# Attention feeding four experts on one core: another chunking of the tokens, spare q and k tiles for the first chunk, and a new instruction order

## The chip, the cores and the metric

One core of one Trainium2 chip runs the whole kernel. The metric is device time in microseconds (us) of one execution, the median of several. Engines are named as in the profile: PE is TensorE's matmuls, PEld its weight loads, DVE is VectorE, ACT is ScalarE, POOL is GpSimd, SP is SyncE, which here only issues DMAs. SPq and ACTq are the DMA queues that SP and ACT issue to.

## The reference, cut to what matters

```python
# q, k, v: [4, 8, 576, 64] f32; tau 0.02; w1 [4, 512, 1024]; w2 [4, 1024, 512]; domain_probs [2304, 4]
scores = scale * q @ k.T
thresh = max(scores, -1) - tau
scores = where(scores >= thresh, scores, -1e9)
attn = exp(scores - max(scores, -1))
x = (attn / (sum(attn, -1) + 1e-9)) @ v         # heads side by side: [2304, 512]
p = domain_probs / (sum(domain_probs, -1) + 1e-9)
for e in range(4):
    out += p[:, e:e + 1] * (relu(x @ w1[e]) @ w2[e])
```

There are 32 heads of 576 queries, and 2304 tokens that pass through all four experts.

## The kernel before

**Number format.** An f32 operand is split into a high part (rounded to fp32r by an ACT copy, names in `_hi`) and a low part (the rest, names in `_lo`, made by POOL or DVE). A product is then hi*hi + lo*hi + hi*lo: three matmuls of one pass each.

**Chunks.** The experts work on chunks of tokens (`CHUNKS`): 384, 512, 384, 512, 512. For a chunk of n tokens each expert has 8 "up" groups of 12 matmuls with n moving columns (L848 to L850), and n/128 "down" groups of 24 matmuls with 512 moving columns (L863 to L865). `col_parts` keeps n in one piece up to 512 and halves it above. Groups alternate between the two banks of `e_ps`: group g+2 may start only when ACT has read group g (`h_hi`, L940) and DVE has made the low part (`h_lo`, L1042) or accumulated into `acc` (L1055, L1059). An expert has 16 pieces of weights of 128x512, staged by SP (L709), copied by ACT (`w_hi`, L950) and split by POOL (`w_lo`, L760) or DVE (L1036), in a ring of 14.

**Attention.** Heads go in pairs, one "turn" each. A unit is 128 rows of a pair: four or eight score matmuls with 288 columns into two slots (L782, L783), row maximum (DVE L991), exp (ACT L904), mask and row sum (DVE L1002), reciprocal (DVE L1007, L1009), scaling (POOL L748), five transposes (PE L794), and then the product with v. The 24 units of the first chunk (`LONE`, `solid`) run before any expert work, with an f32 product with v (L806). The other 120 units are spread among the expert matmuls of the chunk before theirs, with a split product (L821, L823). When they are used up, the rest is expert work alone. `VISITS` says which rows of which batch belong to which chunk: before, 24 units for chunk 0, 32 run during chunk 0, 52 during chunk 1, 36 during chunk 2, none later.

**Loads of q and k.** Each turn has one pair of `q_raw` loads (L671) and one of `k_raw` (L679) into the same single tile each. The next turn's load waits until the low part of this turn has been made (`q_lo` on DVE L972, `k_lo` on POOL L733, turn 0's on DVE L977). `v32_load` (L687, L689) waits for the product with v of two turns before. The same SP queue carries the weights and the stores.

**Order.** Every engine walks one list, `ORDER`. `timeline()` gives each step a due time from the constants `ALONE`, `AMONG` and `PLAN`; `settle()` replays the steps on five engines with the durations of `takes()`, and an engine takes the ready step that is due first. The list sets only who comes before whom. At run time every step waits on semaphores, and an engine does not pass a waiting step.

Of the kernel before, what the change touches and what calls it, by code (L numbers as in the profile page):

```python
# [5 lines left out]
F32 = mybir.dt.float32  # L6
# [5 lines left out]
P = 128  # L12
# [26 lines left out]
VISITS = ((0, 0, 0, 384, (0, 0, 0, 0)),  # L39
# [3 lines left out]
PT_COLS = 768  # L43
# [160 lines left out]
def ups_through(t, f):  # L204
# [6 lines left out]

ALONE = dict(load=-9.58, q_hi=6.24, q_lo=16.9, k_hi=3.19, k_lo=-5.05, v_hi=7.8, v_lo=-7.05, max=7.48, thr=16.58,
             exp=9.73, mask=14.89, eps=11.82, rec=0.41, norm=25.81, tr=-3.84, phi=12.87, plo=8.73, pv=18.85,
             xo=23.42, xs=7.11, x_hi=0.71, x_lo=7.48)
AMONG = dict(load=-9.73, q_hi=2.13, q_lo=6.73, k_hi=-6.56, k_lo=-8.85, v_hi=-5.72, v_lo=7.39, max=-2.85, thr=-2.6,
             exp=8.58, mask=2.91, eps=-2.89, rec=7.65, norm=-1.63, tr=10.81, phi=8.04, plo=-0.34, pv=12.11, xo=4.75,
             xs=15.23, x_hi=9.65, x_lo=8.74)
PLAN = dict(first=3.59, period=2.76, experts=17.92, end=13.35, weights=35.63, weight=8.82, prob=19.0)

# [117 lines left out]
PASSES = 0.1  # L337
SLACK = 0.4

# [23 lines left out]
def follows(name, x, half=2):  # L363
# [100 lines left out]
def settle(steps):  # L464
# [28 lines left out]
    def release(step):  # L493
        for s in then.get(step, ()):
            awaits[s] -= 1
            if awaits[s] == 0 and step[1:] != ("slack",) and ENGINE[s[0]] == "PE" and ENGINE[step[0]] != "PE":
                awaits[s] = 1
                then[s, "slack"] = [s]
                landing.append((now + SLACK, len(order), (s, "slack")))
            elif awaits[s] == 0:  # L500
                can[ENGINE[s[0]]].append(s)
# [24 lines left out]
def build(nc, qT, kT, v, tau, dp, w1, w2, out):  # L526
    ctx = ExitStack()
    with ctx:
# [27 lines left out]

        with nc.sbuf_tensor("solid", [P, FT, PAD], F32) as solid, nc.sbuf_tensor("p2", [P, PAD], F32) as p2:
# [3 lines left out]
        acc = sb("acc", [P, WIDEST // P, D])  # L561
        ident = sb("ident", [P, P])
# [22 lines left out]
        def head(turn):  # L585
            pair = PAIRS[turn // 2]
            return pair.b * H + 2 * pair.k + turn % 2

        def q_cols(turn):

            n = PAIRS[turn // 2].n
            return slice(HD, HD + n) if turn % 2 else slice(SEQ - n, SEQ)

        def pt_cols(u):
# [19 lines left out]
        s_dp = sem("s_dp")  # L614
        s_q_ld = sem("s_q_ld")
        s_k_ld = sem("s_k_ld")
        s_v_ld = sem("s_v_ld")
# [37 lines left out]
        ZEROS = 6  # L655
        TURNS32 = 2 * SOLID_PAIRS

        @block.sync
        def _(sp):
            sp.dma_start(tau_col[:, 0:1], tau.to_broadcast([P, 1])).then_inc(s_tau_ld, 16)  # L660
            for half in range(2):
                sp.dma_start(q_raw[half * HD:(half + 1) * HD, 0:PAIRS[0].n], qT[0][:, 0:PAIRS[0].n]).then_inc(s_q_ld, 16)
            for name, x in ORDER:
                if name == "q_load":
                    turn, = x
                    pair = PAIRS[turn // 2]
                    if turn == 0:
                        continue
                    sp.wait_ge(s_qlo, turn)
                    for half in range(2):  # L670
                        sp.dma_start(q_raw[half * HD:(half + 1) * HD, 0:pair.n],  # L671
                                     qT[head(turn)][:, pair.q0:pair.q0 + pair.n]).then_inc(s_q_ld, 16)
                elif name == "k_load":
                    turn, = x
                    if turn == 0:
                        continue
                    sp.wait_ge(s_klo, turn)
                    for half in range(2):
                        sp.dma_start(k_raw[half * HD:(half + 1) * HD, :], kT[head(turn)]).then_inc(s_k_ld, 16)  # L679
                elif name == "v32_load":  # L680
# [19 lines left out]
                elif name == "w_load":  # L700
                    m, = x
                    e, i = m // PIECES % E, m % PIECES
                    if m >= STAGES:
                        if lo_on_dve(m - STAGES):
                            sp.wait_ge(s_wv, lo_counts(m - STAGES)[1])
                        else:
                            sp.wait_ge(s_wl, lo_counts(m - STAGES)[0])
                    src = w1[e, i] if i < FT else w2[e, i - FT]
                    sp.dma_start(stage[:, m % STAGES, :], src).then_inc(s_w_ld[m % STAGES], 16)  # L709
                elif name == "store":  # L710
                    g, = x
                    sp.wait_ge(s_acc, g.index + 1)
                    first = CHUNKS[g.c][2] + g.j * P
                    sp.dma_start(out[first:first + P, :], acc[:, g.j, :]).then_inc(s_out, 16)
            sp.wait_ge(s_out, 16 * TT)

        @block.gpsimd
        def _(pool):
# [151 lines left out]
        def _(act):  # L870
            run, copy = nc.scalar.activation, ACT.Copy
            for half in range(2):
                nc.scalar.dma_start(k_raw[half * HD:(half + 1) * HD, :], kT[0]).then_inc(s_k_ld, 16)
            nc.scalar.dma_start(dp_in, dp).then_inc(s_dp_ld, 16)
            act.wait_ge(s_ident, 2)
            run(warm, ident[:, 0:1], ACT.Exp)
            for name, x in ORDER:
                if name == "q_hi":
                    turn, = x
                    n = PAIRS[turn // 2].n  # L880
                    if turn == 0:
                        act.wait_ge(s_tau, 5)
                    act.wait_ge(s_q_ld, (turn + 1) * 32)
                    if turn >= 2:
                        act.wait_ge(s_s, last_unit(turn - 2) + 1)
                    run(q_hl[turn % 2][:, q_cols(turn)], q_raw[:, 0:n], copy, scale=tau_col[:, 3:4]).then_inc(s_qhi, 1)
                elif name == "k_hi":
                    turn, = x
                    act.wait_ge(s_k_ld, (turn + 1) * 32)
                    if turn >= 2:  # L890
                        act.wait_ge(s_s, last_unit(turn - 2) + 1)
                    run(k_hh[turn % 2][:], k_raw[:], copy).then_inc(s_khi, 1)
                elif name == "v_hi":
# [59 lines left out]
        def _(dve):  # L953
# [12 lines left out]
            for name, x in ORDER:  # L966
                if name == "q_lo":
                    turn, = x
                    n = PAIRS[turn // 2].n
                    dve.wait_ge(s_qhi, turn + 1)  # L970
                    lo = q_hl[turn % 2][HD:P, q_cols(turn)]
                    ve.scalar_tensor_tensor(out=lo, in0=q_raw[HD:P, 0:n], scalar=tau_col[HD:P, 3:4],  # L972
                                            in1=lo.bitcast(F32), op0=ALU.mult, op1=ALU.subtract).then_inc(s_qlo, 1)
                elif name == "k_lo_dve":
                    turn, = x
                    dve.wait_ge(s_khi, turn + 1)
                    ve.tensor_tensor(k_ll[turn % 2][:], k_raw[:], k_hh[turn % 2][:], ALU.subtract).then_inc(s_klo, 1)  # L977
                elif name == "prob":
# [66 lines left out]
                elif name == "acc":  # L1045
                    g, = x
                    tile = CHUNKS[g.c][2] // P + g.j
                    weight = prob[:, g.e, tile:tile + 1]
                    dve.wait_ge(s_dn, g.index + 1)
                    if g.e == 0:  # L1050
                        if g.index == 0:
                            dve.wait_ge(s_dp, 3 + E)
                        if g.c:
                            dve.wait_ge(s_out, CHUNKS[g.c][2] // P * 16)
                        ve.tensor_scalar(acc[:, g.j, :], e_ps[:, g.bank, :], weight, None, ALU.mult  # L1055
                                         ).then_inc(s_acc, 1)
# [26 lines left out]
```

## Time and profile before

| | |
|---|---|
| median of 3 runs | 1091.63 us (1090.91 to 1091.88) |
| the profiled execution | 1088.7 us, span 1086.7 us |
| PE busy | 1061.0 us, 98% of the span |
| DVE busy | 674.6 us, 62% |
| POOL busy | 629.0 us, 58% |
| ACT busy | 562.2 us, 52% |
| DMA | 121.08 MB, mean 111 GB/s |

The span runs from the first to the last instruction. A matmul's own duration in the trace is longer than the distance to the next one's start, since matmuls overlap; the distance between starts is what a matmul costs the engine.

### The profile page before, as it was taken

What the parts mean: (1) busy time and instruction counts of PE and PEld (TensorE: products, weight loads), DVE (VectorE), ACT (ScalarE), POOL (GpSimd) and SP (SyncE); (2) the same over time, 40 slices, a digit from 0 to 9 for tenths busy, and PEclk for the clock granted to TensorE, in tenths of its full rate; (3) what the DMA queues carried; (4) which work ended last, traced back from release to release, by engine and by line L of the source; (5) the groups of instructions that cost most, each with busy time, mean ns of one, the idle gap of its engine ahead of it and who ended that gap; (6) DMA issues with size and microseconds to landing.
All of it is one profiled execution on the core that took longest, in us unless ns stands there. A gap on an engine that the chain in (4) does not pass through costs nothing.

```text
span 1086.7 us, 17018 instructions
## 1 busy us (share of the span) xinstructions
PE 1061.0 (98%) x5752; PEld 931.5 (86%) x5752; DVE 674.6 (62%) x1505; ACT 562.2 (52%) x990; POOL 629.0 (58%) x659
## 2 busy tenths in 40 slices
PE   5899999999999999999999999999999999999998
PEld 5789899899888888888899999988888888888887
DVE  6988788787887788777777878752122133343331
ACT  6776566666766647566475656644233232242330
POOL 6756576767886748667486867656444342232220
PEclk9999999999999999999999999999999999999999
DMA  6534344445544424223333433333333244233311
GB/s 163 155 111 123 87 123 133 131 128 156 148 148 120 137 57 121 92 85 115 103 124 111 127 115 116 90 100 123 94 110 88 72 123 136 87 107 97 107 58 39
DMA packets 96788, 121.08 MB, mean 111 GB/s; under 512 B 41152, under 2 KB 45248, under 8 KB 96704
## 3 DMA queue, kind: packets, MB, share of 16 engines
q1 hardware_dynamic: 96400, 119.68, 37.0%
q8 instruction: 47, 0.77, 0.3%
q10 hardware_dynamic: 304, 0.33, 0.1%
q14 instruction: 37, 0.30, 0.1%
HBM read 115.25 MB, written 4.72 MB: 110 GB/s over the span
## 4 chain that ended last, share of the span: by engine, by line
PE 92%; DVE 4%; issue 1%; ACT 1%; POOL 1%; DMA 1%; SPq 0%; ACTq 0%; DVEq 0%
PE e_ps L863 12%; PE e_ps L865 12%; PE e_ps L864 12%; PE e_ps L848 12%; PE e_ps L850 12%; PE e_ps L849 12%; PE t_ps L794 6%; PE s_ps L782 3%; PE x_ps L821 3%; PE s_ps L783 3%; PE x_ps L823 3%; PE x_ps L806 1%; DVE p L1002 1%; DVE small L991 1%; DVE q_hl L972 0%
## 5 line engine op out<-in xcount | busy, mean ns | idle before, releaser
L760 POOL TENSOR_TENSOR w_lo<-stage,w_hi 128x512 fp32r<-128x512 f32 x272 | 355.8, 1319 | 275.6 <-ACT w_hi L950 275.3
L950 ACT ACTIVATE w_hi<-stage 128x512 fp32r<-128x512 f32 x320 | 194.1, 625 | 177.3 <-PE e_ps L865 120.6
L848 PE MATMUL e_ps<-x_hi,w_hi 128*128 128x512 f32 (+1 forms) x640 | 241.3, 377 | 0.2 <-DVE h_lo L1042 0.2
L850 PE MATMUL e_ps<-x_hi,w_lo 128*128 128x512 f32 (+1 forms) x640 | 236.2, 369 | 0.0
L849 PE MATMUL e_ps<-x_lo,w_hi 128*128 128x512 f32 (+1 forms) x640 | 235.8, 368 | 0.0
L863 PE MATMUL e_ps<-w_hi,h_hi 128*128 128x512 f32 x576 | 229.8, 399 | 0.0
L865 PE MATMUL e_ps<-w_hi,h_lo 128*128 128x512 f32 x576 | 225.2, 391 | 0.0
L864 PE MATMUL e_ps<-w_lo,h_hi 128*128 128x512 f32 x576 | 224.8, 390 | 0.0
L1042 DVE SCALAR_TENSOR_TENSOR h_lo<-e_ps,h_hi 128x512 fp32r<-128x512 f32 (+1 forms) x160 | 101.8, 636 | 127.1 <-ACT h_hi L940 125.1
L940 ACT ACTIVATE h_hi<-e_ps 128x512 fp32r<-128x512 f32 (+1 forms) x160 | 88.6, 554 | 118.0 <-PE e_ps L850 117.2
L904 ACT ACTIVATE p<-s_ps,small 128x576 f32<-128x576 f32 x132 | 97.4, 738 | 73.2 <-DVE small L991 72.7
L850 PEld LDWEIGHTS e_ps<-x_hi,w_lo 128*128 128x128 f32 x640 | 120.1, 188 | 15.6
L848 PEld LDWEIGHTS e_ps<-x_hi,w_hi 128*128 128x128 f32 x640 | 120.3, 188 | 13.7 <-DVE h_lo L1042 0.4
L849 PEld LDWEIGHTS e_ps<-x_lo,w_hi 128*128 128x128 f32 x640 | 120.4, 188 | 13.3
L865 PEld LDWEIGHTS e_ps<-w_hi,h_lo 128*128 128x128 f32 x576 | 108.1, 188 | 23.8
L864 PEld LDWEIGHTS e_ps<-w_lo,h_hi 128*128 128x128 f32 x576 | 108.4, 188 | 18.6
L1002 DVE SCALAR_TENSOR_TENSOR p<-s_ps,small,p 128x576 f32<-128x576 f32 x132 | 107.7, 816 | 26.4 <-ACT p L904 22.9
L863 PEld LDWEIGHTS e_ps<-w_hi,h_hi 128*128 128x128 f32 x576 | 108.3, 188 | 18.5
L748 POOL TENSOR_SCALAR p<-p,small 128x576 f32<-128x576 f32 x144 | 110.6, 769 | 22.9 <-DVE small L1009 11.5
L991 DVE TENSOR_REDUCE small<-s_ps 128x1 f32<-128x576 f32 x132 | 99.7, 756 | 34.2 <-PE s_ps L783 32.6
L915 ACT ACTIVATE pt_hi<-t_ps 128x640 fp32r<-128x640 f32 x120 | 84.4, 703 | 53.5 <-PE t_ps L794 52.2
L1059 DVE SCALAR_TENSOR_TENSOR acc<-e_ps,prob,acc 128x512 f32<-128x512 f32 x54 | 40.5, 750 | 111.2 <-PE e_ps L865 110.8
(64 smaller groups left out, 1465.0 us busy)
## 6 DMA issues: line engine op xcount, KB each, us to landing
stage<-w SPq DMA_DIRECT2D x320, 256.0 KB, 2.9
k_raw<-kT SPq DMA_DIRECT2D x94, 144.0 KB, 2.8
v_raw<-v SPq DMA_DIRECT2D x40, 128.0 KB, 2.2
out<-acc SPq DMA_DIRECT2D x18, 256.0 KB, 2.0
q_raw<-qT SPq DMA_DIRECT2D x32, 144.0 KB, 2.9
q_raw<-qT SPq DMA_DIRECT2D x16, 96.0 KB, 2.6
v_raw<-v SPq DMA_DIRECT2D x80, 16.0 KB, 2.1
q_raw<-qT SPq DMA_DIRECT2D x16, 80.0 KB, 2.4
```

Source lines behind the costliest of these rows:

```text
L748: gp.tensor_scalar(tile, tile, col(total, u), 1.0, ALU.mult, ALU.mult).then_inc(s_norm, 1)
L760: gp.tensor_tensor(w_lo[:, m % RING, :], stage[:, m % STAGES, :], w_hi[:, m % RING, :], ALU.subtract).then_inc(s_wl, 1)
L848: mm(ps[:, 0:n], w_hi[:, piece, tile], x_hi[:, k, cols], start=k == 0, stop=False)
L849: mm(ps[:, 0:n], w_hi[:, piece, tile], x_lo[:, k, cols], start=False, stop=False)
L850: op = mm(ps[:, 0:n], w_lo[:, piece, tile], x_hi[:, k, cols], start=False, stop=k == KT - 1)
L863: mm(ps, h_hi[:, f, tile], w_hi[:, piece, :], start=f == 0, stop=False)
L864: mm(ps, h_hi[:, f, tile], w_lo[:, piece, :], start=False, stop=False)
L865: op = mm(ps, h_lo[:, f, tile], w_hi[:, piece, :], start=False, stop=f == FT - 1)
L950: run(w_hi[:, m % RING, :], stage[:, m % STAGES, :], copy).then_inc(s_wh, 1)
L991: ve.tensor_reduce(col(neg_m, u), s_slot(u), AX.XY, ALU.max, negate=True).then_inc(s_max, 1)
L1002: ve.scalar_tensor_tensor(out=tile, in0=s_slot(u), scalar=col(thr, u), in1=tile, op0=ALU.is_ge, op1=ALU.mult, accum_out=col(total, u)).the ...
L1042: ve.scalar_tensor_tensor(out=h_lo[:, g.j, c0:c0 + n], in0=e_ps[:, g.bank, 0:n], scalar=0.0, in1=h_hi[:, g.j, c0:c0 + n], op0=ALU.max, op1 ...
```

## The change

Three things, in one diff: the chunks become 384, 384, 384, 512 and 640 tokens (with `x_hi` and `x_lo` narrower, `h_hi` and `h_lo` wider, and the fifth tile of `acc` put into `x_sum`); the first eight turns alternate between two `q_raw` and two `k_raw` tiles; and the constants of the order are new, with a slack for each kind of step in place of one for all that wait for PE.

With the new `VISITS` 24 units belong to chunk 0, 24 run during chunk 0, 24 during chunk 1, 36 during chunk 2, 36 during chunk 3. The 640 tokens of the last chunk go in two halves of 320 columns.

```diff
-X_COLS = 1408
-X_FIRST = 128
+X_COLS = 1152
+X_FIRST = 0
 CHUNKS = tuple((n, (X_FIRST + first) % X_COLS, first)
-               for n, first in ((384, 0), (512, 384), (384, 896), (512, 1280), (512, 1792)))
-WIDEST = 512
+               for n, first in ((384, 0), (384, 384), (384, 768), (512, 1152), (640, 1664)))
+WIDEST = 640
 VISITS = ((0, 0, 0, 384, (0, 0, 0, 0)),
-          (1, 0, 384, 192, (0, 384, 0, 384)), (1, 1, 0, 320, (0, 0, 0, 0)),
-          (2, 1, 320, 256, (0, 512, 256, 0)), (2, 2, 0, 576, (0, 384, 0, 384)),
-          (3, 3, 0, 576, (0, 384, 0, 384)))
+          (1, 0, 384, 192, (0, 384, 0, 384)), (1, 1, 0, 192, (0, 384, 0, 384)),
+          (2, 1, 192, 384, (0, 0, 0, 0)),
+          (3, 2, 0, 576, (0, 384, 0, 384)),
+          (4, 3, 0, 576, (0, 384, 0, 384)))
...
-PLAN = dict(first=3.59, period=2.76, experts=17.92, end=13.35, weights=35.63, weight=8.82, prob=19.0)
+PLAN = dict(first=8.09, period=2.59, experts=13.93, end=12.09, weights=31.47, weight=8.78, prob=13.78)
...
-SLACK = 0.4
+SLACK = dict(s=0.31, tr=0.4, pv=0.75, pv32=1.38, up=0.42, down=-0.01, q_load=0.5, k_load=0.49, v32_load=3.06,
+             v_load=1.47, w_load=2.68, store=2.83, p_out=-0.18, p_in=6.71)
...
     if name == "k_load":
-        return [(k_low(x - 1), x - 1)] if x else []
-    if name in ("q_load", "v_load"):
+        return [(k_low(raw_before(x)), raw_before(x))] if raw_before(x) >= 0 else []
+    if name == "q_load":
+        return [("q_lo", raw_before(x))] if raw_before(x) >= 0 else []
+    if name == "v_load":
...
+def raw_before(turn):
+    return turn - 2 if turn <= 2 * SOLID_PAIRS else turn - 1
...
+        def q_in(turn):
+            return (q_raw2 if turn < TURNS32 and turn % 2 else q_raw)[:, 0:PAIRS[turn // 2].n]
+        def k_in(turn):
+            return k_raw2 if turn < TURNS32 and turn % 2 else k_raw
...
-                    sp.wait_ge(s_qlo, turn)
+                    if raw_before(turn) >= 0:
+                        sp.wait_ge(s_qlo, raw_before(turn) + 1)
...
-                    sp.wait_ge(s_klo, turn)
+                    if raw_before(turn) >= 0:
+                        sp.wait_ge(s_klo, raw_before(turn) + 1)
```

The constants of `ALONE` and `AMONG` all change too. The load semaphores become one for even and one for odd turns, and POOL's `k_lo` of turn 1 waits for that of turn 0.

## Rows read from the trace of the kernel before

**Rows 1.** The page: busy us (share of the span) xinstructions.

```profile
PE 1061.0 (98%) x5752; PEld 931.5 (86%) x5752; DVE 674.6 (62%) x1505; ACT 562.2 (52%) x990; POOL 629.0 (58%) x659
```

**Rows 2.** Windows by stage: length, busy us (x instructions) of each engine, clock, DMA.

```profile
0.00:7.82 7.82, 0.00 (x0) 0.03 (x1) 1.97 (x7) 3.30 (x5) 2.23 (x12) 1.00 0.62 141
7.82:83.00 75.18, 64.01 (x477) 59.38 (x478) 67.11 (x179) 54.04 (x90) 51.55 (x49) 1.00 0.49 141
83.00:534.00 451.00, 447.78 (x2557) 398.18 (x2556) 360.87 (x836) 280.36 (x499) 313.96 (x353) 1.00 0.41 119
534.00:723.00 189.00, 188.77 (x1128) 175.66 (x1127) 144.17 (x351) 117.15 (x206) 139.63 (x153) 1.00 0.36 108
723.00:1086.70 363.70, 360.43 (x1597) 298.29 (x1595) 100.49 (x135) 107.34 (x190) 121.67 (x93) 1.00 0.32 97
```

**Rows 3.** PE's longest wait after the first: total us, times, longest.

```profile
PE s_ps L782 <- DVE p L1002: 6.0, 6, 1.7
```

**Rows 4.** Timeline around 30 us: start, us, what, idle before and releaser.

```profile
26.57 1.23 SPq L671 DMA_DIRECT2D q_raw<-qT  x2
...
29.79 0.61 ACT L886 ACTIVATE q_hl<-q_raw,small 128x384 fp32r<-128x384 f32 x1 [0.69 <-DMA q_raw<-qT]
...
31.14 0.74 PE L794 MATMUL t_ps<-ident,p 128*128 128x128 f32 x5 [1.51 <-ACT solid L911]
...
31.66 0.82 DVE L1002 SCALAR_TENSOR_TENSOR p<-e_ps,small,p 128x576 f32<-128x576 f32 x1 [0.54 <-ACT p L904]
```

**Rows 5.** Timeline of the end of the first stage, DVE and PE.

```profile
76.60 0.82 DVE L1002 SCALAR_TENSOR_TENSOR p<-s_ps,small,p 128x576 f32<-128x576 f32 x1 [0.91 <-ACT p L904]
...
79.07 0.76 DVE L991 TENSOR_REDUCE small<-s_ps 128x1 f32<-128x576 f32 x1 [1.25 <-PE s_ps L783]
...
80.19 1.32 DVE L972 SCALAR_TENSOR_TENSOR q_hl<-q_raw,small,q_hl 64x192 fp32r<-64x192 f32 x1
...
82.43 0.40 PE L782 MATMUL s_ps<-k_hh,q_hl 128*128 128x288 f32 x1 [1.73 <-DVE p L1002]
```

**Rows 6.** PE timeline, ends of four unbroken runs: 10, 16, 7 and 21 steps.

```profile
304.14 0.39 PE L849 MATMUL e_ps<-x_lo,w_hi 128*128 128x512 f32 x1
...
306.43 0.40 PE L850 MATMUL e_ps<-x_hi,w_lo 128*128 128x512 f32 x1
...
609.12 0.34 PE L849 MATMUL e_ps<-x_lo,w_hi 128*128 128x384 f32 x1
...
611.92 0.34 PE L850 MATMUL e_ps<-x_hi,w_lo 128*128 128x384 f32 x1
...
652.34 0.31 PE L823 MATMUL x_ps<-pt_lo,v_hl 128*128 128x320 f32 x1
...
653.36 0.31 PE L821 MATMUL x_ps<-pt_hi,v_hl 128*128 128x320 f32 x1
...
911.23 0.39 PE L848 MATMUL e_ps<-x_hi,w_hi 128*128 128x512 f32 x1
...
915.99 0.39 PE L848 MATMUL e_ps<-x_hi,w_hi 128*128 128x512 f32 x1
```

**Rows 7.** Groups by shape: the product with v at four widths (busy us, mean ns).

```profile
L821 PE MATMUL x_ps<-pt_hi,v_hl 128*128 128x320 f32 x80 | 23.8, 310 | 1.3 <-DVE pt_hi L1019 1.3
L821 PE MATMUL x_ps<-pt_hi,v_hl 128*128 128x256 f32 x80 | 19.9, 283 | 0.0
L821 PE MATMUL x_ps<-pt_hi,v_hl 128*128 128x192 f32 x80 | 18.5, 272 | 0.2 <-DVE pt_hi L1019 0.2
L821 PE MATMUL x_ps<-pt_hi,v_hl 128*128 128x384 f32 x40 | 13.4, 335 | 0.0
```

**Rows 8.** Timeline, expert work alone: ACT and DVE behind an up group.

```profile
909.45 2.20 ACT L950 ACTIVATE w_hi<-stage 128x512 fp32r<-128x512 f32 x4 [11.86 <-PE e_ps L865]
912.11 0.60 ACT L940 ACTIVATE h_hi<-e_ps 128x512 fp32r<-128x512 f32 x1 [0.46 <-PE e_ps L850]
...
912.74 0.69 DVE L1042 SCALAR_TENSOR_TENSOR h_lo<-e_ps,h_hi 128x512 fp32r<-128x512 f32 x1 [0.22 <-ACT h_hi L940]
```

More of the change, by code:

```diff
@@ L206, in ups_through @@
     return (UPS_TO[t - 1] if t else 0) + (f + 1) * len(col_parts(CHUNKS[t // E][0]))
[L212 to L217, printed above, removed]
-PLAN = dict(first=3.59, period=2.76, experts=17.92, end=13.35, weights=35.63, weight=8.82, prob=19.0)
+ALONE = dict(load=-2.08, q_hi=10.62, q_lo=16.34, k_hi=-0.65, k_lo=-8.21, v_hi=11.52, v_lo=-5.83, max=2.99, thr=7.62,
+             exp=-3.17, mask=9.76, eps=11.78, rec=2.4, norm=10.47, tr=-10.67, phi=15.15, plo=20.1, pv=23.54,
+             xo=20.47, xs=8.18, x_hi=-5.45, x_lo=8.37)
+AMONG = dict(load=-2.61, q_hi=3.67, q_lo=4.68, k_hi=-9.95, k_lo=-10.32, v_hi=2.32, v_lo=10.17, max=-10.08,
+             thr=-10.31, exp=6.29, mask=0.54, eps=-19.54, rec=-0.22, norm=5.46, tr=10.98, phi=9.41, plo=1.95,
+             pv=12.89, xo=1.76, xs=13.26, x_hi=3.9, x_lo=-5.4)
+PLAN = dict(first=8.09, period=2.59, experts=13.93, end=12.09, weights=31.47, weight=8.78, prob=13.78)
 def halves_of(u):
@@ L495, in release @@
             awaits[s] -= 1
-            if awaits[s] == 0 and step[1:] != ("slack",) and ENGINE[s[0]] == "PE" and ENGINE[step[0]] != "PE":
+            slack = SLACK.get(s[0])
+            if awaits[s] == 0 and step[1:] != ("slack",) and slack and ENGINE[step[0]] != ENGINE[s[0]]:
                 awaits[s] = 1
                 then[s, "slack"] = [s]
-                landing.append((now + SLACK, len(order), (s, "slack")))
+                landing.append((now + slack, len(order), (s, "slack")))
             elif awaits[s] == 0:
@@ L570, in build @@
         e_ps = ctx.enter_context(nc.psum_tensor("e_ps", [P, 2, 512], F32))
+        TURNS32 = 2 * SOLID_PAIRS
         def halves(ap):
@@ L614, in build @@
         s_dp = sem("s_dp")
-        s_q_ld = sem("s_q_ld")
-        s_k_ld = sem("s_k_ld")
+        s_q_ld = [sem(f"s_q_ld{i}") for i in range(2)]
+        s_k_ld = [sem(f"s_k_ld{i}") for i in range(2)]
         s_v_ld = sem("s_v_ld")
@@ L661, in _ @@
             for half in range(2):
-                sp.dma_start(q_raw[half * HD:(half + 1) * HD, 0:PAIRS[0].n], qT[0][:, 0:PAIRS[0].n]).then_inc(s_q_ld, 16)
+                sp.dma_start(q_in(0)[half * HD:(half + 1) * HD, :], qT[0][:, 0:PAIRS[0].n]).then_inc(s_q_ld[0], 16)
             for name, x in ORDER:
@@ L668, in _ @@
                         continue
-                    sp.wait_ge(s_qlo, turn)
+                    if raw_before(turn) >= 0:
+                        sp.wait_ge(s_qlo, raw_before(turn) + 1)
                     for half in range(2):
-                        sp.dma_start(q_raw[half * HD:(half + 1) * HD, 0:pair.n],
-                                     qT[head(turn)][:, pair.q0:pair.q0 + pair.n]).then_inc(s_q_ld, 16)
+                        sp.dma_start(q_in(turn)[half * HD:(half + 1) * HD, :],
+                                     qT[head(turn)][:, pair.q0:pair.q0 + pair.n]).then_inc(s_q_ld[turn % 2], 16)
                 elif name == "k_load":
@@ L676, in _ @@
                         continue
-                    sp.wait_ge(s_klo, turn)
+                    if raw_before(turn) >= 0:
+                        sp.wait_ge(s_klo, raw_before(turn) + 1)
                     for half in range(2):
-                        sp.dma_start(k_raw[half * HD:(half + 1) * HD, :], kT[head(turn)]).then_inc(s_k_ld, 16)
+                        sp.dma_start(k_in(turn)[half * HD:(half + 1) * HD, :], kT[head(turn)]
+                                     ).then_inc(s_k_ld[turn % 2], 16)
                 elif name == "v32_load":
@@ L713, in _ @@
                     first = CHUNKS[g.c][2] + g.j * P
-                    sp.dma_start(out[first:first + P, :], acc[:, g.j, :]).then_inc(s_out, 16)
+                    sp.dma_start(out[first:first + P, :], acc_tile(g.j)).then_inc(s_out, 16)
             sp.wait_ge(s_out, 16 * TT)
@@ L879, in _ @@
                     turn, = x
-                    n = PAIRS[turn // 2].n
                     if turn == 0:
                         act.wait_ge(s_tau, 5)
-                    act.wait_ge(s_q_ld, (turn + 1) * 32)
+                    act.wait_ge(s_q_ld[turn % 2], (turn // 2 + 1) * 32)
                     if turn >= 2:
                         act.wait_ge(s_s, last_unit(turn - 2) + 1)
-                    run(q_hl[turn % 2][:, q_cols(turn)], q_raw[:, 0:n], copy, scale=tau_col[:, 3:4]).then_inc(s_qhi, 1)
+                    run(q_hl[turn % 2][:, q_cols(turn)], q_in(turn), copy, scale=tau_col[:, 3:4]).then_inc(s_qhi, 1)
                 elif name == "k_hi":
                     turn, = x
-                    act.wait_ge(s_k_ld, (turn + 1) * 32)
+                    act.wait_ge(s_k_ld[turn % 2], (turn // 2 + 1) * 32)
                     if turn >= 2:
                         act.wait_ge(s_s, last_unit(turn - 2) + 1)
-                    run(k_hh[turn % 2][:], k_raw[:], copy).then_inc(s_khi, 1)
+                    run(k_hh[turn % 2][:], k_in(turn)[:], copy).then_inc(s_khi, 1)
                 elif name == "v_hi":
@@ L968, in _ @@
                     turn, = x
-                    n = PAIRS[turn // 2].n
                     dve.wait_ge(s_qhi, turn + 1)
                     lo = q_hl[turn % 2][HD:P, q_cols(turn)]
-                    ve.scalar_tensor_tensor(out=lo, in0=q_raw[HD:P, 0:n], scalar=tau_col[HD:P, 3:4],
+                    ve.scalar_tensor_tensor(out=lo, in0=q_in(turn)[HD:P, :], scalar=tau_col[HD:P, 3:4],
                                             in1=lo.bitcast(F32), op0=ALU.mult, op1=ALU.subtract).then_inc(s_qlo, 1)
@@ L1054, in _ @@
                             dve.wait_ge(s_out, CHUNKS[g.c][2] // P * 16)
-                        ve.tensor_scalar(acc[:, g.j, :], e_ps[:, g.bank, :], weight, None, ALU.mult
+                        ve.tensor_scalar(acc_tile(g.j), e_ps[:, g.bank, :], weight, None, ALU.mult
                                          ).then_inc(s_acc, 1)
@@ L1058, in _ @@
                         dve.wait_ge(s_acc, g.index + 1 - CHUNKS[g.c][0] // P)
-                        ve.scalar_tensor_tensor(out=acc[:, g.j, :], in0=e_ps[:, g.bank, :], scalar=weight,
-                                                in1=acc[:, g.j, :], op0=ALU.mult, op1=ALU.add).then_inc(s_acc, 1)
+                        ve.scalar_tensor_tensor(out=acc_tile(g.j), in0=e_ps[:, g.bank, :], scalar=weight,
+                                                in1=acc_tile(g.j), op0=ALU.mult, op1=ALU.add).then_inc(s_acc, 1)
 def kernel(q, k, v, tau, moe_domain_probs, moe_w1, moe_w2):
```

16 lines of the change are left out of this document (10 added, 6 removed).

## The prediction

> **What bounds the kernel now.** I read the busy time first: PE is busy 98% of the span, no other engine above 62% [rows 1]. So a change pays in two ways only: fewer or cheaper matmuls, or less idle PE. The windows by stage say where PE idles; the granted clock is 1.00 in all of them, the 2.4 GHz level [rows 2]. Length minus PE busy gives 7.8 us before the first matmul (loads and splits of turn 0, which the change leaves alone), 11.2 us in the first stage (75.18 - 64.01), 3.2 us up to 534 us, 0.2 us up to 723 us, and 3.3 us at the end, after the last matmul (accumulate, store). The end stays too. What better loads and a better order can win back at most is therefore 11.2 + 3.2 + 0.2 = 14.6 us. PE's list of waits names the sort of stall: the next unit's scores wait for the mask that frees a score slot, 6.0 us in six waits [rows 3].
>
> In the first stage the second bound is close: DVE is busy 67.1 of 75.2 us [rows 2], so it idles only 8.1 us, some 1.4 of them before the first row maximum can exist. ACT (54.0) and POOL (51.6) have room.
>
> **Part 1, the chunks.** This is matmul work, and every term is a count times a distance between starts. The distances: 384 columns 175 ns (2.80 us over 16 steps), 320 columns 146 ns (1.02 over 7), 512 columns 229 ns amid attention (2.29 over 10) and 227 ns in expert work alone (4.76 over 21) [rows 6]. The 320-column rows are of the product with v, another operand but the same engine and the same two-operand form; a line through 384 (175) and 512 (227) gives 149 ns, so 146 to 149.
>
> Up groups: 4 experts x 8 groups x 12 = 384 matmuls for each chunk, twice that where the chunk is halved. Before: two chunks of 384 (768 x 0.175 = 134.4), chunk 1 (384 x 0.229 = 87.9), chunks 3 and 4 alone (768 x 0.227 = 174.3), together 396.6 us. After: three chunks of 384 (1152 x 0.175 = 201.6), one of 512, now amid attention (87.9), one of 640 (768 x 0.146 = 112.1), together 401.6 us. The columns are the same; 384 more matmuls each bring a fixed part. **+5.0 us** (+7.3 with 149 ns).
>
> Down groups: 1728 matmuls of 512 columns in both. Ten of the 18 token tiles ran amid attention, now thirteen do: 3 x 96 x 2 ns = **+0.6 us**.
>
> Product with v: `VISITS` and `Part` give 56 parts of nine matmuls and 15,360 columns in both. 16, 16, 16 and 8 parts of 192, 256, 320 and 384 become 24, 8, 8 and 16. Durations differ between shapes as distances do, and a narrow part saves less than a wide one costs: 272 + 335 - 283 - 310 = 14 ns [rows 7], times 8 x 9 = **+1.0 us**. Score matmuls (640), transposes (720) and the f32 product (240) keep count and shape. The narrow `x_hi` and `x_lo` remove the wrapped copies on ACT and POOL, which are idle there: nothing.
>
> Matmul work is thus up by **6.6 us**, bounds 5 to 9.
>
> The Trainium skill (TensorE: Matmul & The Clock Gate, the section on the clock gate) gives a warm matmul as N / 2.4 GHz plus about 2.5 ns. By that the 384 extra matmuls would cost an estimated 1.0 us in place of 5.0. Here the trace disagrees: it would give 216 ns for 512 columns, the rows have 227 in the cleanest stretch [rows 6]. The sum stays with the rows.
>
> What the chunks do to the other engines: the stretch during chunk 1 had 52 units and now has 24, chunk 0 has 24 for 32, chunk 2 keeps 36, and 36 go into chunk 3, which had none. Fewer units per us in the stretch where most of the later stalls are (3.2 us before 534 us, against 0.2 after, where 36 units share a 384 chunk [rows 2]). That last row is also the proof that the new density is bearable: it is the densest that the new kernel has. I take 2 of the 3.4 us as won, bounds 3.4 won and 3 lost, by a reshuffle that puts one stall of 1 to 1.7 us, the size seen in rows 3, at two new places.
>
> **Part 2, the second q and k tiles.** The stall that they aim at is there once in clear form. SP issues a `q_raw` load at 26.57 us, only after the low part of the turn before; it lands near 29.8, where ACT stands before `q_hi`; the copy out of the transposes stands behind it in ACT's queue, so the next transposes wait 1.51 us; but the mask on DVE behind it is late by 0.54 us only [rows 4]. The load can now be issued a whole turn earlier, and that wait goes. What is late next is DVE: PE's gaps of the first stage are mostly DVE's pace, and what counts is DVE's idle time. I take 0.8 us for this part, bounds 0 and the 1.5 us of PE's wait in those rows. No cost stands against it: the DMAs are as many, and SP has gaps; POOL's added wait for turn 0's low part is on a step that DVE finished long before.
>
> **Part 3, the order.** At the end of the first stage DVE idles 0.91 and 1.25 us, then runs a 1.32 us `q_lo` of a later turn, and PE waits 1.73 us before the stage ends [rows 5]. The new `PLAN` makes the LONE period 2.59 for 2.76 and starts the experts sooner, so I expect part of this back: 1.7 us, bounds 5 won (all of DVE's idle time left after part 2) and 1 lost. An estimate, since what the replay decides is not to be read from the trace.
>
> **The sum.** 6.6 - 2.0 - 0.8 - 1.7 = +2.1 us. One more cost is in the last chunk. A group of 320 columns is over in 12 x 0.146 = 1.75 us instead of 2.72. In the run of rows 6 that holds a group's border, the next group begins three steps after 911.23, at 911.91. `h_hi` starts 0.20 us later and `h_lo` is over at 912.74 + 0.69 = 913.43, 1.52 us after the border, with 512 columns [rows 6, 8]; with 320 I estimate some 0.3 us less (the two durations by the share of the columns would give 0.5 less), which fits into 1.75. But at each expert's start four weight copies in a row hold ACT for 2.20 us from 909.45 [rows 8], that is until 2.5 us after the group's start at 911.91 - 2.72 = 909.19. A first short group would want `h_hi` at 1.95 and get it 0.5 us late; its bank is then free at about 3.4, just when the third group wants it at 3.5, and later if DVE has a weight piece of the same burst in hand. I take 0.25 us for each of four experts: **+1.0 us**, bounds 0 and 4 (1 us each). Sum: **+3.1 us**. Against the profiled execution: 1088.7 + 3.1 = 1091.8. The runs' median is 2.9 us above that execution, so the forecast is 1091.6 + 3.1 = **1094.7 us**, 0.28% slower. 0.2% (2.2 us) is about what can be told from no change.
>
> **The rivals.**
> *A, no change to be measured.* The stalls won are 6 to 10 us of the 14.6 instead of 4.5: the first stage gives 4, the middle all 3.4. For it: DVE's idle time of 8 us leaves room. Against it: it would have to be nearly all used. 6.6 + 1 - 7.4 = +0.2, 1091.8 us.
> *B, faster: the first stage ends earlier because DVE puts off later units.* Before the experts begin, DVE also works for chunk 1's turns: three units' scores and three `q_lo` fall before 83 us. At the 0.76, 0.82 and 1.32 us of a maximum, a mask and a `q_lo` [rows 5] that is up to 3 x 2.9 = 8.7 us of DVE. Put behind the start, which a chunk 0 with 24 instead of 32 units can afford, the experts start at 75 to 78 us instead of 83. PE then loses 2 us of score work that it did early, net 5 to 6 us more than my 2.5 in the first stage. 3.1 - 6 = -2.9: 1088.7 us. It decides from about 5.3 us beyond my sum.
> *C, slower by much: the short groups of the last chunk.* If DVE takes a `w_lo` (0.69 us alone, `h_lo` as long [rows 8]) before `h_lo`, the bank is free at about 2.0 us after the border (1.2 and most of another 0.69, plus what POOL's traffic adds), 0.2 late. Every second group has such a piece, 32 times: +6 to +8 us, 1101 us. In the present order `w_lo` comes behind `h_lo`, which speaks against it.
> *D, the skill's price of a matmul.* With 1.0 for 5.0 us the sum is -0.9 us, 1090.7: no change.
>
> **Chances.** My case (slower by 2.2 to 7 us) 0.43; A 0.27; D 0.03, and B's weak half, 0.08, also ends within 0.2%; B proper, faster, 0.14; C 0.05. That gives slower 0.48, same 0.38, faster 0.14. The range of my case alone is 1093.8 to 1098; for 8 in 10 it takes in A and the weak half of B, and on the other side the bounds of the unknown costs: 1089 to 1099.
>
> **What the profile after would show.** PE x5752 becomes x6136 (384 more). Up matmuls of 320 columns, 768 of them, 146 to 149 ns apart. PE idle between its first matmul and the first expert matmul 8 to 9 us instead of 11.2; the first expert matmul, before at the border of 83 us [rows 2], near 80.5. ACT no longer idle for a `q_raw` load around 30 us. Under 1.5 us of PE idle between there and the last unit. In the last chunk PE idle for `h_lo` at most a few tenths, at each expert's start. The prediction is wrong if the 320-column matmuls lie at 136 ns, if the first stage ends before 77 us (B), or if every second group of the last chunk shows a gap (C).

## The result, and the profile after

The changed kernel takes 1098.41 us (median of 6 runs, 1096.39 to 1099.28), the kernel before 1090.8 us in the same series. The ratio is 1.0064, 95% interval 1.0053 to 1.0075: 0.64% or 7.0 us slower by the ratio, 7.6 us by the medians. The forecast was 1094.7 us, 0.28% slower, range 1089 to 1099.

The page after, beside [rows 1]: busy us, share, instructions.

```profile
span 1096.9 us, 17843 instructions
PE 1072.2 (98%) x6136; PEld 969.7 (88%) x6136; DVE 677.1 (62%) x1537; ACT 564.8 (51%) x1018; POOL 628.4 (57%) x655
```

PE does 384 more matmuls, as counted. The two profiled executions differ by 10.2 us of span: 11.2 us more PE busy, 1.0 us less idle. That pair exaggerates a little, since the profiled run of before was one of its quickest (1088.7 us, with a mean clock of 1.000, where that of the changed kernel has 0.998).

The windows by stage, after: length, busy us of PE, PEld, DVE, ACT, POOL, clock, DMA. They answer to [rows 2]; the borders are the first scores, the first expert matmul and the last product with v, which in the kernel before ends at 728.4 us, not at the 723 of [rows 2].

```profile
0.00:8.06 8.06, 0.00 (x0) 0.03 (x1) 1.97 (x7) 2.76 (x4) 2.22 (x12) 1.00 0.70 154
8.06:81.36 73.30, 65.20 (x478) 61.72 (x478) 64.44 (x178) 53.80 (x91) 50.86 (x49) 0.98 0.53 143
81.36:764.30 682.94, 678.04 (x3945) 617.45 (x3944) 517.38 (x1208) 420.70 (x751) 495.73 (x534) 1.00 0.42 122
764.30:1096.90 332.60, 328.95 (x1719) 290.50 (x1717) 93.37 (x145) 87.57 (x173) 79.62 (x61) 1.00 0.27 78
```

Read them as length minus PE busy. In the first stage PE now idles 8.1 us instead of 11.2, and the experts start at 81.4 instead of 83.1. Amid the experts it idles 4.9 instead of 3.4 or so. Two things are new. The first stage shows a granted clock of 0.98, where all of before's windows had 1.00, and practically the same matmuls (478 against 477) keep PE busy for 65.2 us instead of 64.0.

Where the clock fell (same columns), and what PE did just before:

```profile
40.00:42.00 2.00, 1.16 (x8) 0.95 (x9) 1.86 (x8) 1.37 (x3) 0.00 (x0) 0.99 0.48 103
42.00:44.00 2.00, 2.00 (x11) 2.00 (x11) 1.81 (x7) 1.31 (x3) 1.29 (x2) 0.50 0.99 277
44.00:46.00 2.00, 2.00 (x13) 2.00 (x13) 1.97 (x2) 0.81 (x2) 1.90 (x2) 0.65 0.26 99
```

```profile
40.18 0.74 PE L823 MATMUL t_ps<-ident,p 128*128 128x128 f32 x5 [1.37 <-ACT solid L939]
41.58 0.40 PE L811 MATMUL e_ps<-k_hh,q_hl 128*128 128x288 f32 x1 [0.66 <-DVE p L1029]
...
42.39 2.34 PE L835 MATMUL x_ps<-solid 128*128 128x128 f32 x10
...
52.91 1.28 PE L835 MATMUL x_ps<-solid 128*128 128x128 f32 x10
```

After gaps of 1.37 and 0.66 us the clock is at 0.50, the 1.2 GHz level, for two to three microseconds, and ten matmuls take 2.34 us instead of 1.28. Those gaps alone do not decide it. The kernel with 16 early transposes (below) has the same two in its profiled run, and the clock stays at 1.00:

```profile
39.00 0.74 PE L824 MATMUL t_ps<-ident,p 128*128 128x128 f32 x5 [1.36 <-ACT solid L940]
40.41 0.40 PE L812 MATMUL e_ps<-k_hh,q_hl 128*128 128x288 f32 x1 [0.67 <-DVE p L1030]
```

```profile
42.00:44.00 2.00, 2.00 (x19) 2.00 (x19) 1.90 (x6) 2.00 (x4) 1.93 (x2) 1.00 0.67 250
```

Nor is the drop a mark of the new order. The kernel with the halves (below) keeps the first stage of the kernel before, and in its profiled run (mean clock 0.997) the granted clock is at 0.50 from 32 to 36 us, behind gaps of 1.20 and 2.34 us. Five of the six runs of the changed kernel have a mean clock of 0.998. Of 20 runs of the kernel before in one series, the four at 1.000 took 1089.1 to 1089.8 us, the sixteen at 0.996 to 0.998 took 1089.9 to 1094.2. So most runs of either kernel have the lower mean.

The up groups of 320 columns in the last chunk, first an undisturbed run of 40 steps, then the third group of an expert:

```profile
935.00 0.31 PE L877 MATMUL e_ps<-x_hi,w_hi 128*128 128x320 f32 x1
...
940.87 0.31 PE L878 MATMUL e_ps<-x_lo,w_hi 128*128 128x320 f32 x1
```

```profile
873.88 0.31 PE L879 MATMUL e_ps<-x_hi,w_lo 128*128 128x320 f32 x1
874.31 0.41 PE L877 MATMUL e_ps<-x_hi,w_hi 128*128 128x320 f32 x1
874.56 0.31 PE L878 MATMUL e_ps<-x_lo,w_hi 128*128 128x320 f32 x1
```

ACT and DVE at the same place:

```profile
870.77 1.68 ACT L978 ACTIVATE w_hi<-stage 128x512 fp32r<-128x512 f32 x3 [11.81 <-PE e_ps L894]
872.47 0.44 ACT L968 ACTIVATE h_hi<-e_ps 128x320 fp32r<-128x320 f32 x1
```

```profile
872.48 1.37 DVE L1063 TENSOR_TENSOR w_lo<-stage,w_hi 128x512 fp32r<-128x512 f32 x1 [0.35 <-ACT w_hi L978]
873.78 0.48 DVE L1069 SCALAR_TENSOR_TENSOR h_lo<-e_ps,h_hi 128x320 fp32r<-128x320 f32 x1
```

A 320-column matmul costs 5.87 / 40 = 147 ns. At 873.88 the distance is 0.43 and then 0.25, so 0.38 us are lost to the bank; the same pair stands at 929.64, 985.40 and 1041.16, once for each expert, 1.5 us in all. The burst of weight copies on ACT is only three long before `h_hi`; it is the weight piece of 1.37 us on DVE that `h_lo` waits behind.

### The profile page after: what moved, and what is told of

It reads as the page before. It is cut to its first block, busy times and chain, and to the rows that moved or that the text cites. A ratio compares the mean times of both kernels' runs of the same rounds, so it can differ in the third digit from the quotient of the medians.

```text
span 1096.9 us, 17843 instructions
## 1 busy us (share of the span) xinstructions
PE 1072.2 (98%) x6136; PEld 969.7 (88%) x6136; DVE 677.1 (62%) x1537; ACT 564.8 (51%) x1018; POOL 628.4 (57%) x655
## 4 chain that ended last, share of the span: by engine, by line
PE 87%; DVE 6%; ACT 2%; DMA 2%; issue 2%; POOL 1%; SPq 0%; ACTq 0%; DVEq 0%
PE e_ps L892 12%; PE e_ps L894 12%; PE e_ps L893 12%; PE e_ps L877 10%; PE e_ps L879 10%; PE e_ps L878 10%; PE t_ps L823 6%; PE s_ps L811 4%; PE s_ps L812 3%; PE x_ps L850 3%; PE x_ps L852 2%; PE x_ps L835 2%; DMA stage<-w 1%; DVE q_hl L999 1%; DVE p L1029 1%
## 5 line engine op out<-in xcount | busy, mean ns | idle before, releaser
L978 ACT ACTIVATE w_hi<-stage 128x512 fp32r<-128x512 f32 x320 | 196.9, 625 | 161.5 <-PE e_ps L894 120.4
L877 PE MATMUL e_ps<-x_hi,w_hi 128*128 128x384 f32 (+2 forms) x768 | 264.9, 345 | 1.2 <-DVE h_lo L1069 0.7
L879 PE MATMUL e_ps<-x_hi,w_lo 128*128 128x384 f32 (+2 forms) x768 | 258.5, 337 | 0.0
L878 PE MATMUL e_ps<-x_lo,w_hi 128*128 128x384 f32 (+2 forms) x768 | 258.1, 336 | 0.0
L1069 DVE SCALAR_TENSOR_TENSOR h_lo<-e_ps,h_hi 128x384 fp32r<-128x384 f32 (+2 forms) x192 | 106.5, 555 | 115.3 <-ACT h_hi L968 114.0
L968 ACT ACTIVATE h_hi<-e_ps 128x384 fp32r<-128x384 f32 (+2 forms) x192 | 94.1, 491 | 137.3 <-PE e_ps L879 136.6
L877 PEld LDWEIGHTS e_ps<-x_hi,w_hi 128*128 128x128 f32 x768 | 144.4, 188 | 7.7 <-DVE h_lo L1069 3.0
L879 PEld LDWEIGHTS e_ps<-x_hi,w_lo 128*128 128x128 f32 x768 | 144.2, 188 | 5.3
L878 PEld LDWEIGHTS e_ps<-x_lo,w_hi 128*128 128x128 f32 x768 | 144.5, 188 | 4.2
L1029 DVE SCALAR_TENSOR_TENSOR p<-s_ps,small,p 128x576 f32<-128x576 f32 x132 | 107.7, 816 | 29.5 <-ACT p L932 26.6
L777 POOL TENSOR_SCALAR p<-p,small 128x576 f32<-128x576 f32 x144 | 111.1, 772 | 22.4 <-DVE small L1036 11.2
L1041 DVE TENSOR_TENSOR pt_lo<-t_ps,pt_hi 128x512 fp32r<-128x512 f32 x120 | 82.5, 687 | 48.5 <-ACT pt_hi L943 47.9
```

What stands on the lines that cost most here:

```text
L777: gp.tensor_scalar(tile, tile, col(total, u), 1.0, ALU.mult, ALU.mult).then_inc(s_norm, 1)
L877: mm(ps[:, 0:n], w_hi[:, piece, tile], x_hi[:, k, cols], start=k == 0, stop=False)
L878: mm(ps[:, 0:n], w_hi[:, piece, tile], x_lo[:, k, cols], start=False, stop=False)
L879: op = mm(ps[:, 0:n], w_lo[:, piece, tile], x_hi[:, k, cols], start=False, stop=k == KT - 1)
L978: run(w_hi[:, m % RING, :], stage[:, m % STAGES, :], copy).then_inc(s_wh, 1)
L1029: ve.scalar_tensor_tensor(out=tile, in0=s_slot(u), scalar=col(thr, u), in1=tile, op0=ALU.is_ge, op1=ALU.mult, accum_out=col(total, u)).the ...
```

## The experiments

The ratio after each is to the kernel before, with its interval, timed on the same chip.

### The grid: chunks, tiles, order

**Tiles alone.** The chunk constants, `ALONE`, `AMONG`, `PLAN` and `SLACK` of before; the list is replayed with the looser dependency.

```diff
-        return [(k_low(x - 1), x - 1)] if x else []
+        return [(k_low(raw_before(x)), raw_before(x))] if raw_before(x) >= 0 else []
...
+            return (q_raw2 if turn < TURNS32 and turn % 2 else q_raw)[:, 0:PAIRS[turn // 2].n]
```

> The kernel before with the second q and k tiles of the first eight turns alone (old chunks, old constants, old slack; the order is replayed with the looser dependency). Chunk theory (the loss is 384 more matmuls and their borders, about +10 us of PE work): no loss here, the time within 1 us of before, with the q_raw wait of 1.5 us near 30 us gone and PE idle of the first stage 10 to 11 us against 11.2. Order theory (the loss comes from how the steps are ordered, by new stalls and by clock drops): also within 2 us, either sign. Tile theory (spare tiles bring loads forward into other transfers and cost time): 2 us or more slower.

Measured 1098.47 us, 1.0073 [1.0058, 1.0087]: 7.4 us slower. PE idles 13.5 us in the first stage and 7.5 amid the experts (before: 11.2 and 3.4). My expectation of at most 2 us was wrong, and of the theories as I had put them only the tile theory fitted. In this list the loads of q come early: those of turns 1 to 4 are issued at 4.9, 8.7, 13.5 and 17.2 us, against 8.1, 14.8, 26.6 and 31.1 in the kernel before.

**Old chunks, second tiles, new constants and slacks.**

```diff
-               for n, first in ((384, 0), (384, 384), (384, 768), (512, 1152), (640, 1664)))
+               for n, first in ((384, 0), (512, 384), (384, 896), (512, 1280), (512, 1792)))
```

> Old chunks, second tiles, and the new constants and slacks. Chunk theory: 1 to 3 us faster than before, since the first stage keeps its 3 us less PE idle and the 10 us of matmul work are gone; PE busy about 1061 to 1063. Order theory: 2 to 6 us slower than before, with PE idle amid the experts above 5 us or a clock below 1.00 in the first stage.

Measured 1087.67 us, 0.9966 [0.9954, 0.9978]: 3.4 us faster than before and 10.7 us faster than the changed kernel, from which it differs in the chunks alone. Its windows:

```profile
8.09:81.70 73.61, 65.39 (x477) 61.90 (x478) 64.52 (x178) 53.74 (x91) 50.95 (x49) 0.98 0.51 142
81.70:727.60 645.90, 642.49 (x3710) 577.72 (x3709) 506.63 (x1190) 397.80 (x707) 456.58 (x506) 1.00 0.40 116
```

The 8.2 us of idle in the first stage and the clock of 0.98 are those of the changed kernel, so both come with tiles and order. The middle idles 3.4 us, as before. The loads of q are about as early as with the tiles alone (4.9, 8.7, 16.0 and 19.0 us), so under this list early loads do not cost the 7.4 us.

**New chunks, second tiles, old constants and slack.**

> New chunks and second tiles, with the old constants and the old slack. Chunk theory: 8 to 12 us slower than before, so as slow as the changed kernel or up to 4 us slower still, PE busy about 1071. Order theory: clearly faster than the changed kernel, 2 to 5 us slower than before.

Measured 1113.33 us, 1.0201 [1.0184, 1.0218]: 22 us slower, worse than either theory allowed. PE is busy 1074.7 us and idles 12.5 us in the first stage and 11.0 in the middle. Against the tiles alone the chunks cost 15 us under the old constants, against 10.7 under the new.

**The changed kernel with one q and one k tile.**

```diff
-    return turn - 2 if turn <= 2 * SOLID_PAIRS else turn - 1
+    return turn - 1
...
+            return q_raw[:, 0:PAIRS[turn // 2].n]
```

> The changed kernel with the single q and k tile of before (the order replayed with the tighter dependency). By the trace of before the second tiles are worth about 1 us, so 0 to 2 us slower than the changed kernel, 8 to 10 us slower than before. If the spare tiles were what costs time, it is 2 us or more faster than the changed kernel.

Measured 1099.02 us, 1.0074 [1.006, 1.0087]. That is 0.6 us above the changed kernel, less than this timing resolves.

**Order alone**: old chunks, one tile each, new constants and slacks.

> Old chunks, one q and one k tile as before, with the new constants and slacks alone. With both (second tiles and constants) the time was 1087.7 us, 3.4 us faster than before. If the order does it and the tiles add about 1 us: 1088 to 1089.5. If the second tiles are what lets the new order work: 1091 or more.

Measured 1088.05 us, 0.997 [0.9961, 0.998]. The new order is worth 3.3 to 3.6 us (by the ratio and by the medians) without the tiles; the tiles add at most some tenths. In the profiled runs PE idles 9.1 us in the first stage without the second tiles and 8.2 with them.

**Tiles with the list of before**: as the tiles alone, but `follows()` keeps the old dependency, so every engine's list is the same as before.

> The kernel before with the second q and k tiles, and every engine's list exactly as before: the loads only need not wait so long on the chip. The kernel with tiles alone (list replayed with the looser dependency) was 7.4 us slower than before. If the replay's reshuffle did that, this one is within 1 us of before or up to 1.5 us faster, with the 1.5 us wait near 30 us gone. If the tiles themselves cost time (loads that start earlier and meet others), it is 3 us or more slower.

Measured 1090.73 us, 0.9991 [0.998, 1.0002]: no change. This kernel and the one with the tiles alone differ in nothing but the list, so the 7.4 us of the tiles alone come from the replay's reshuffled list. It does not test early loads, since its own hardly move; that they cost nothing is seen under the new list alone. What in the list costs the time is not shown. And the wait that I had promised away is still there:

```profile
24.77 0.38 SPq L711 DMA_DIRECT2D solid<-v  x1
...
25.75 1.24 SPq L702 DMA_DIRECT2D k_raw<-kT  x2
27.03 1.23 SPq L693 DMA_DIRECT2D q_raw<-qT  x2
```

```profile
30.27 0.61 ACT L911 ACTIVATE q_hl<-q_raw,small 128x384 fp32r<-128x384 f32 x1 [0.70 <-DMA q_raw<-qT]
```

```profile
31.62 0.74 PE L820 MATMUL t_ps<-ident,p 128*128 128x128 f32 x5 [1.54 <-ACT solid L936]
```

The load of q is issued at 27.03 us although its own tile has long been free: it stands in SP's queue behind a load of v that starts at 24.77. SP had issued nothing from about 20.8 us on. In the list that load of v is next, and its only wait is for the product with v of two turns before. The trace of the kernel before has the same order, with the q load of [rows 4] at its end:

```profile
20.44 1.07 SPq L709 DMA_DIRECT2D stage<-w  x2
24.31 0.38 SPq L687 DMA_DIRECT2D solid<-v  x1
...
25.29 1.23 SPq L679 DMA_DIRECT2D k_raw<-kT  x2
```

### The price of a matmul

**Halves.** The kernel before, with the up groups of its last two chunks in halves of 256.

```diff
-def col_parts(n):
-    return ((0, n),) if n <= 512 else ((0, n // 2), (n // 2, n // 2))
+def col_parts(n, c):
+    return ((0, n),) if c < 3 else ((0, n // 2), (n // 2, n // 2))
```

> The kernel before, with the up groups of its last two chunks (expert work alone) in two halves of 256 columns: 768 more matmuls for the same columns, nothing else. This measures the price of a matmul apart from its columns. By the rows (256 columns 119 to 120 ns apart, 512 columns 227) 1536 x 0.1195 - 768 x 0.227 = +9 us, and at each of eight expert starts a bank wait of 0.4 to 0.7 us, +4 us, together 11 to 15 us slower than before. By 2.5 ns for each matmul it is +2 us and the bank waits, 2 to 6 us slower.

Measured 1104.29 us, 1.0125 [1.0109, 1.0141]: 12.7 us slower. A run of 16 steps:

```profile
940.04 0.28 PE L849 MATMUL e_ps<-x_lo,w_hi 128*128 128x256 f32 x1
...
941.96 0.28 PE L850 MATMUL e_ps<-x_hi,w_lo 128*128 128x256 f32 x1
```

The distance is 120 ns. With 512 columns at 226.7 ns [rows 6] the columns cost 0.417 ns each, which is 2.4 GHz, and what is left is 13.4 ns for each matmul with its weight load. The 320 columns of the changed kernel fit: 133.3 + 13.4 = 146.7 ns, measured 147. The 768 more matmuls cost 1536 x 0.1200 - 768 x 0.2267 = 10.2 us. In the profiled runs the stretch behind the last product with v grows by 14.2 us (358.2 to 372.4), 11.4 of them PE busy and 2.8 idle, in four waits:

```profile
PE e_ps L848 <- DVE h_lo L1042: 2.8, 4, 0.7
```

The medians show less, 12.7. Three of this kernel's four runs have a mean clock of 1.000, and the four runs of the kernel before with that clock have a median of 1089.4 us; against those it is 14.7 slower. Rival D, by the Trainium skill (TensorE: Matmul & The Clock Gate, the clock gate's section) some 2.5 ns, is ruled out for these fp32r matmuls: it would have made this kernel 2 to 6 us slower.

### The clock

**Early transposes**, on top of the old chunks with tiles and new order. The transposes fill a tile that nobody reads yet; no output depends on them.

```diff
             pe.wait_ge(s_zero, ZEROS)
+            for _ in range(16):
+                nc.tensor.transpose(t_ps[:, 0:P], ident[:], ident[:])
```

> Old chunks, second tiles, new constants, and 16 more transposes of the identity on PE before the first scores, from about 3.5 us on, into a tile that nobody reads yet. In the kernel that it is made from, the first matmuls of 288 columns lie 0.24 us apart instead of 0.13 until about 22 us, and a stretch from 42 to 46 us has a granted clock of 0.5. If what PE did before decides when full speed begins, the scores from 8 us on are 0.13 apart, the first stage ends 1 to 2 us sooner and the kernel is 1 to 2 us faster than 1087.7. If the first stage goes by DVE's pace alone, the time stays within 1 us of 1087.7.

Measured 1085.81 us, 0.9953 [0.994, 0.9966]: 1.9 us less than without by the medians, 1.4 by the ratios, whose intervals overlap. The scores from 8 us on still lie 0.24 us apart, so the gain did not come the way that I had expected; the profiled run is one without the drop near 42 us.

**And 8 more ahead of each transposes group of units 2 to 5 and 8 to 11.**

```diff
+                    if index < 2 and at >= 2:
+                        if index:
+                            pe.wait_ge(s_xl, index)
+                        for _ in range(8):
+                            nc.tensor.transpose(x_ps[:, 1 - index, 0:P], ident[:], ident[:])
```

> The kernel with the 16 early transposes, and 8 more transposes of the identity ahead of PE's wait for the scaled rows in units 2 to 5 and 8 to 11, into the bank of the product with v that is free then. Where PE would wait anyway they cost nothing and keep it busy. If the drop of the clock near 42 us follows from PE's two gaps just before it (1.37 and 0.67 us), no stretch below 1.00 is left in most runs and the kernel is 1 to 2 us faster than with the early ones alone. If the added 64 transposes (0.11 us each, 7 us in all) lie mostly where PE was not idle, it is 2 to 5 us slower.

Measured 1088.19 us, 0.9973 [0.9963, 0.9983]: 2.4 us slower than the early ones alone. In the profiled run the first stage has a clock of 1.00 throughout, and PE idles less, but it works 7 us more, mostly where it had no gap. Other runs of it still show a mean clock of 0.995. Whether the filling stops the drop stays open; it does not pay.

**22 early ones, and 6 in each of PE's first two gaps** (before the scores of units 2 and 3), in place of the 64.

> As the kernel with 16 early transposes (1085.8 us), with 22 of them and 6 more in each of PE's two gaps before the scores of units 2 and 3, so that PE has hardly a gap from 2.9 us on. With 16 the distance of 0.24 us between the 288-column matmuls lasted to about 19 us, with none to about 21. If unbroken work brings full speed earlier, the distance is 0.13 before 12 us and the kernel is 0.5 to 2 us faster than 1085.8. If not, it is within 0.5 us of it.

Measured 1084.38 us, 0.9933 [0.9918, 0.9947], the fastest kernel of the study, 7.3 us faster than before in its series. Its first scores, and below those of the kernel with 16:

```profile
2.90 4.33 PE L797 MATMUL t_ps<-ident 128*128 128x128 f32 x22 [2.90 <-POOL ident L753]
7.52 0.40 PE L815 MATMUL s_ps<-k_hh,q_hl 128*128 128x288 f32 x1 [0.29 <-DVE q_hl L1003]
7.75 0.29 PE L816 MATMUL s_ps<-k_ll,q_hl 128*128 128x288 f32 x1
7.89 0.29 PE L815 MATMUL s_ps<-k_hh,q_hl 128*128 128x288 f32 x1
```

```profile
2.90 3.67 PE L797 MATMUL t_ps<-ident 128*128 128x128 f32 x16 [2.90 <-POOL ident L753]
8.13 0.61 PE L812 MATMUL s_ps<-k_hh,q_hl 128*128 128x288 f32 x1 [1.55 <-DVE q_hl L1000]
8.54 0.44 PE L813 MATMUL s_ps<-k_ll,q_hl 128*128 128x288 f32 x1
8.78 0.44 PE L812 MATMUL s_ps<-k_hh,q_hl 128*128 128x288 f32 x1
```

With a gap of 1.55 us before the scores they lie 0.24 us apart, at 1.2 GHz, until about 19 us; with 22 transposes and a gap of 0.29 us they lie 0.13 apart at once. Which of the two does it was not separated. The clock still falls later in that run: it is at 0.50 from 28 to 30 us.

**The same additions on the changed kernel.**

> The changed kernel with the 22 early transposes and the 6 and 6 in PE's first gaps. The same addition took 3.3 us off the kernel with the old chunks (1087.7 to 1084.4). If the cost of the new chunks is matmul work at full speed, apart from the clock at the start, this one is 10 to 12 us slower than the one with old chunks: 1094.4 to 1096.4, and 3 us faster than the changed kernel.

Measured 1094.44 us, 1.0035 [1.0023, 1.0046]. The ratios with new and old chunks, 1.0035 and 0.9933, lie 1.0% apart: 11 us, as without the early transposes. Its first scores too lie 0.13 us apart, but the clock is at 0.50 from 14 to 18 us. It walks the list of the changed kernel, and its middle idles 2.9 us, not 4.9.

## Why the prediction came out as it did

The direction was right and the time lies in the range, 3.7 us above the point. Part of that is luck: I had added the change to 1091.6 us for the kernel before, which in this series took 1090.8. As a change, +3.1 us was forecast and +7.0 (by the ratio) to +7.6 (by the medians) came, at the edge of the range, whose upper end was +7.4. By its steps:

**Up groups, "+5.0 us": mis-sized.** From the changed kernel against old chunks with the same tiles and order: adding the distances from each matmul's start to the next, without the idle, gives 402.9 us with the old chunks and 411.4 with the new, +8.5 us. The price of a matmul was right (147 ns for 146, 0.6 us). The bank waits at each expert's start, forecast at 1.0 us, are 1.5, and are in these 8.5. So 6.0 us stand against 8.5, and 2.0 of the 2.5 are left. They are amid attention, where the 384-column matmuls average 181 ns over all and 174 to 175 in unbroken runs.

About half of that is no cost. In the trace of before, five transposes and the matmuls behind them:

```profile
608.39 0.71 PE L794 MATMUL t_ps<-ident,p 128*128 128x128 f32 x5
608.86 0.42 PE L848 MATMUL e_ps<-x_hi,w_hi 128*128 128x384 f32 x1
```

The next matmul starts at 609.12 [rows 6], 0.26 us later. But the one at 608.86 starts some 30 ns after the last transpose does (608.39 + 4 x 0.11 = 608.83). Over the traces the medians are 28 ns from the last transpose's start to the next matmul's and 258 from there to the one after, where undisturbed transposes lie 109 apart and undisturbed 384-column matmuls 174. 28 + 258 = 286 ns, and 109 + 174 = 283: the border is as good as free, and the trace books some 84 ns of the transpose with the matmul behind it. With the new chunks 11 more of these borders are before up matmuls, 0.9 us. The other half is real: waits too short to show as idle, the longest of them (0.16 to 0.25 us) before scores that wait for the mask. I priced only unbroken runs, and so put these waits at nothing.

**Product with v, "+1.0", and down groups, "+0.6":** by the same sum 67.6 to 68.1 us (67.0 in the kernel before), and 399.6 to 400.2. Right in size.

**"I take 2 of the 3.4 us as won": not won.** This is the step that failed. Fewer units per us did not remove stalls; the middle idles 4.9 us, against 3.4 before and 3.4 with old chunks and the new order. Two waits make up 3.1 of the 4.9: 1.38 us at 203.0 for rows scaled by POOL, and 1.70 at 399.8 for `pt_hi` of DVE. That is the case of my bound, a stall of 1 to 1.7 us at two new places. How much of it comes is not fixed by the chunks: with one tile the middle idles 3.7 us, and with the changed kernel's list and the early transposes 2.9, where the wait near 200 us is down to 0.3. All that is sure is that the 2 us were not won. Under the old constants the chunks add 3.5 us there (7.5 to 11.0). What makes the chunks stall more is not settled.

**The order, "1.7 us", and the tiles, "0.8 us": sum right, reason half wrong.** The first stage idles 3.1 us less, forecast 2.5. In time the order does it without the tiles. The cause that I named for the wait near 30 us, the single tile, was not its cause: the load stood behind another load's wait in SP's queue. I read what the q load had last waited for by its own semaphore in the code, and not what stood before it in its queue.

**The clock was not in the sum.** I had written 1.00 for all windows and took it for constant. In the profiled pair the same matmuls in the first stage take 1.2 to 1.4 us more, but that is the pair: the profiled run of before has a mean clock of 1.000 and most of its runs have 0.998 or less. At like clocks the loss stays. At 0.998 the changed kernel has a median of 1098.7 us (5 runs) and the kernel before 1091.3 (42 runs of four series), at 1.000 it is 1096.4 (one run) and 1089.6 (12 runs): 7.4 and 6.8 us. So the clock does not explain the miss, and what makes it drop in one run and not in the next is not shown.

The rivals. A and B are out: the chunks alone cost more than all the stalls won, and the first stage ends at 81.4 us, not before 78. C, the weight piece before `h_lo`, is right in kind, but at four places, not thirty-two. D is out.

So the change is two changes of opposite sign: the new order gives 3.4 us with the tiles, the new chunks take 10.7. Of these 10.7 the profiles show 9.0 us more PE busy (1063.2 to 1072.2) and, in a span that is 10.8 us longer, 1.5 us more idle in the middle and 0.5 behind it. By the distances the work from 88 us on grows by 9.6 us. The counts times the undisturbed distances make 6.4 of them, as forecast (6.6). The other 3.2 are waits too short to show as idle: those for the bank in the 320-column groups, and some 1.9 us among the 384-column ones.

## What to carry to other kernels

When one engine is full, count its instructions and price each apart from its size: here 384 more matmuls at 13.4 ns, 5.1 us, alone outweighed the 3.4 us that the better order won. Add the distances between starts over whole stages too: here waits of 0.1 to 0.2 us before the next matmul counted as busy. And before a longer distance is called a cost, look at the one ahead of it, which may be shorter by as much. Time a chunking and an order apart, with the other held fixed; and a list that was searched for one set of dependencies can lose more by being replayed with looser ones (7.4 us) than the loosening gives. Before a buffer is doubled to let a load start earlier, look at what stands ahead of the load in its queue.

## What the runs showed that I had not expected

The granted clock reads 1.00 in the first microseconds of the profiles, though the distances of 0.24 us for 288 columns are those of 1.2 GHz. Only the distances show it. The 34 unneeded transposes ahead of and between the first scores are worth some 3.3 us, 0.3%, and work with either chunking (3.2 us by the ratios with the new chunks).

The spread of the kernel before, 1089 to 1094 us, goes with its mean clock: 0.002 of it come with about 1.7 us (over four series a median of 1091.3 us at 0.998 against 1089.6 at 1.000). That the clock is the cause was not tested.
